# The attention stage ahead of two projection layers, with its queues, its tensor work and its copies in another order

### What is the reference?

```python
# attention in chunks of 32 queries: 4 batches, 8 heads, 768 positions, width 64
for c in range(nc):
    q_c = q[:, :, 32*c : 32*c + 32]
    k_ctx = k[:, :, l_start:r_end]          # 16 positions left, 8 right, cut at the ends
    k_full = concatenate([mem_k, k_ctx])    # 8 memory keys ahead
    scores = scale * q_c @ k_full.T
    a = exp(scores - max(scores))
    a = a / (sum(a) + 1e-9)
    out[:, :, chunk] = a @ v_full
x = out.reshape(3072, 512)
# first layer pair
h = x @ w_in;   g = h - tanh(h);                        x = g @ w_out   # 512 -> 2048 -> 512
# second layer pair
h = x @ w_in2;  g = max(h, 0) + alpha * min(h, 0);      y = g @ w_out2
```

### Which lines change?

TensorE runs the `mix` of a unit one turn later, behind the `turn_prob` of the next. ScalarE takes the turned probabilities two units behind the exponentials and the result three units behind, where both were one unit behind. The queue issues the stage's loads ahead of the stores of the summed weights, and the small load of alpha comes last; VectorE negates alpha at the end of block 1 and not in unit 2. There are seven buffers each for q/k and v, where there were eight and five. The splits of x and of the first weights move towards the end of the stage, and 8 weight units are loaded in it, not 12. `window_at` begins at step 10, not 8, in the blocks after the first.

```diff
--- before.py
+++ after.py
@@ -27,7 +27,7 @@
 QW = QB + KEYS
 NU = NJ // 2
 LEAD = 3
-QR, VR, PR = 8, 5, 4
+QR, VR, PR = 7, 7, 4
 MASKED = 1.0e30
 
 
@@ -67,7 +67,7 @@
 
 JOBS0 = 5
 
-FIRST = 12
+FIRST = 8
 
 
 def window_layout(q, k, v, mem_k, mem_v):
@@ -219,7 +219,7 @@
 
 def window_at(b, v):
 
-    return 50 * v // (BW - 1) if b == 0 else 8 + 48 * v // (BW - 1)
+    return 50 * v // (BW - 1) if b == 0 else 10 + 46 * v // (BW - 1)
 
 
 def windows_due(b, k, lag):
@@ -559,36 +559,36 @@
             load_qk(0)
             load_qk(1)
             load_v(0)
+            load_qk(2)
             load_job(0)
-            load_qk(2)
             load_v(1)
             load_qk(3)
+            load_v(2)
             load_job(1)
-            load_v(2)
             load_qk(4)
             load_v(3)
             load_qk(5)
             load_job(2)
             load_v(4)
             load_qk(6)
-            load_qk(7)
-            sp.dma_start(alpha_sb[:, :], alpha[:, :]).then_inc(alpha_in, 16)
-            store_job(0)
             load_v(5)
             load_job(3)
+            load_qk(7)
+            load_v(6)
             load_job(4)
+            load_v(7)
+            load_unit(0)
+            store_job(0)
+            for n in range(1, 7):
+                load_unit(n)
+            store_job(1)
+            load_unit(7)
             load_job(5)
-            store_job(1)
-            load_v(6)
-            for n in range(4):
-                load_unit(n)
             store_job(2)
-            load_v(7)
-            for n in range(4, FIRST):
-                load_unit(n)
             store_job(3)
+            first_windows(0)
             store_job(4)
-            first_windows(0)
+            sp.dma_start(alpha_sb[:, :], alpha[:, :]).then_inc(alpha_in, 16)
 
             for b in range(BLOCKS):
                 for p in range(PB):
@@ -827,11 +827,13 @@
             for u in range(LEAD):
                 scores(u)
             pe.wait_ge(ident_ready, 2)
-            for u in range(BU):
-                turn_prob(u)
+            for u in range(BU + 1):
+                if u < BU:
+                    turn_prob(u)
                 if u + LEAD < BU:
                     scores(u + LEAD)
-                mix(u)
+                if u >= 1:
+                    mix(u - 1)
             pe.wait_ge(masked, masks(BU - 1))
             pe.wait_ge(rcp_ready, BU)
             pe.wait_ge(probT_ready, BU)
@@ -973,8 +975,7 @@
                 normalize(u)
                 if 1 <= u <= JOBS0:
                     job_sums(u - 1)
-                if u >= BU - 3:
-                    weights_low(FIRST // 3 * (u - BU + 3), FIRST // 3 * (u - BU + 4))
+            weights_low(0, FIRST)
 
             n = FIRST
             for b in range(BLOCKS):
@@ -1164,19 +1165,22 @@
                 take_u2(b, 0)
                 high(b, 0, 1)
 
-            for u in range(BU + 1):
+            for u in range(BU + 3):
                 if u < BU:
                     exps(u)
-                if u >= 1:
-                    take_probT(u - 1)
-                if u in (5, 6, 7):
-                    for i in {5: (1, 2, 3), 6: (5, 6), 7: (4, 7)}[u]:
+                if 2 <= u < BU + 2:
+                    take_probT(u - 2)
+                if u >= 3:
+                    take_x(u - 3)
+                if u == BU - 1:
+                    for i in (1, 2, 3):
                         x_high(act, 0, i, 0)
-                if u >= 1:
-                    take_x(u - 1)
-                if u >= BU - 3 and u < BU:
-                    weights_high(FIRST // 3 * (u - BU + 4))
-            for i in (1, 2, 3, 5, 6, 4, 7):
+                if u == BU:
+                    for i in (5, 6, 4, 7):
+                        x_high(act, 0, i, 0)
+                if u == BU + 1:
+                    weights_high(FIRST)
+            for i in (1, 5, 2, 6, 4, 7, 3):
                 x_high(act, 0, i, 1)
 
             open_block(0)
@@ -1434,23 +1438,18 @@
                     mask_max(u)
                 if u >= 1:
                     inverse_sum(u - 1)
-                if u == 2:
-                    dve.wait_ge(alpha_in, 16)
-                    dve.tensor_scalar(nalpha[:, :], alpha_sb[:, :], -1.0, None, ALU.mult).then_inc(nalpha_ready, 1)
-                if u == 5:
-                    for t in (1, 2, 4, 3):
+                if u >= BU - 1:
+                    for t in {BU - 1: (1, 2), BU: (4, 3)}[u]:
                         x_sum(dve, 0, t, 0)
-                if u in (6, 7):
-                    for i in {6: (1, 5, 2), 7: (6, 7, 4, 3)}[u]:
-                        x_low(dve, 0, i, 0)
-            for t in (1, 2, 4):
+            for i in (1, 2, 3, 5, 6, 4, 7):
+                x_low(dve, 0, i, 0)
+            for t, i in ((1, 1), (2, 5), (4, 2)):
                 x_sum(dve, 0, t, 1)
-            for i in (1, 5, 2, 6):
                 x_low(dve, 0, i, 1)
+            x_low(dve, 0, 6, 1)
             x_sum(dve, 0, 3, 1)
             for i in (7, 4, 3):
                 x_low(dve, 0, i, 1)
-            dve.wait_ge(nalpha_ready, 1)
 
             open_block(0)
             for b in range(BLOCKS):
@@ -1513,6 +1512,10 @@
                             x_low(dve, b + 1, {0: 1, 2: 2, 4: 6, 6: 5}[p])
                         if more and i == 4 and p in (0, 2, 4):
                             x_low(dve, b + 1, {0: 7, 2: 4, 4: 3}[p])
+                if b == 1:
+                    dve.wait_ge(alpha_in, 16)
+                    dve.tensor_scalar(nalpha[:, :], alpha_sb[:, :], -1.0, None, ALU.mult).then_inc(nalpha_ready, 1)
+                    dve.wait_ge(nalpha_ready, 1)
                 if more:
                     open_block(b + 1)
                 else:
```

### What does the profiler show before the change?

How to read it: one execution, slowest core, us unless ns; L and a number is a source line. 1 busy time by engine, 2 the same in 40 slices (tenths; PEclk the granted TensorE clock), 3 DMA queues, 4 the chain that set the end, 5 groups by cost and what they waited for, 6 DMA issues and landing times.

```text
span 1116.7 us, 18361 instructions
## 1 busy us (share of the span) xinstructions
PE 1045.0 (94%) x5760; PEld 840.7 (75%) x5760; DVE 841.2 (75%) x1285; ACT 715.1 (64%) x1357; POOL 508.8 (46%) x558
## 2 busy tenths in 40 slices
PE   5449999989989999999999999999999999999998
PEld 4437777866767778888888888876688888888886
DVE  3637778879578786957759858879768869588784
ACT  3545666558456555956659577776477777577763
POOL 2554888503768750079930655400765302656100
PEclk9759999999999999999999999999999999999999
DMA  9724787695677788767697443375443486433673
GB/s 312 235 67 138 225 258 235 222 289 174 196 235 223 235 277 238 227 199 220 211 293 222 134 156 95 95 245 184 141 152 98 146 264 199 152 99 104 193 212 105
DMA packets 191535, 215.17 MB, mean 193 GB/s; under 512 B 19152, under 2 KB 166608, under 8 KB 191440
## 3 DMA queue, kind: packets, MB, share of 16 engines
q1 hardware_dynamic: 191440, 213.99, 61.9%
HBM read 167.78 MB, written 46.14 MB: 192 GB/s over the span
## 4 chain that ended last, share of the span: by engine, by line
PE 76%; DVE 7%; POOL 6%; DMA 4%; ACT 2%; issue 2%; SPq 2%; ACTq 0%; DVEq 0%
PE ps L735 24%; PE ps L736 23%; PE ps L737 23%; POOL wr L965 4%; PE ps L694 2%; DMA alpha_sb<-in_alpha 2%; DVE hl L1398 2%; PE ps L717 2%; DMA wraw<-w_scr 2%; PE ps L706 1%; DVE xraw L925 1%; DVE wr L1318 1%; SPq L549 1%; PE ps L666 1%; DVE s L1387 1%
## 5 line engine op out<-in xcount | busy, mean ns | idle before, releaser
L965 POOL TENSOR_TENSOR wr<-wraw,wr 128x256 fp32r<-128x256 f32 x384 | 363.5, 974 | 460.1 <-ACT wr L1073 458.7
L1398 DVE TENSOR_TENSOR hl<-s,hl 128x512 fp32r<-128x512 f32 x336 | 233.9, 711 | 67.1 <-ACT hl L1147 66.2
L735 PE MATMUL ps<-xs,wr 128*128 128x512 f32 x672 | 271.1, 403 | 10.0 <-POOL wr L965 5.5
L735 PE MATMUL ps<-hl,wr 128*128 128x512 f32 x672 | 266.9, 397 | 10.8 <-DVE hl L1398 6.7
L736 PE MATMUL ps<-xs,wr 128*128 128x512 f32 x672 | 264.0, 393 | 0.0
L737 PE MATMUL ps<-xs,wr 128*128 128x512 f32 x672 | 263.8, 393 | 0.0
L737 PE MATMUL ps<-hl,wr 128*128 128x512 f32 x672 | 262.5, 391 | 0.0
L736 PE MATMUL ps<-hl,wr 128*128 128x512 f32 x672 | 262.3, 390 | 0.0
L1073 ACT CAST wr<-wraw 128x512 fp32r<-128x512 f32 (+1 forms) x356 | 207.7, 596 | 71.7 <-DMA wraw<-w_scr 50.5
L1147 ACT CAST hl<-s 128x512 fp32r<-128x512 f32 x336 | 201.6, 622 | 44.8 <-PE ps L737 43.4
L735 PEld LDWEIGHTS ps<-hl,wr 128*128 128x128 f32 x672 | 126.3, 188 | 51.0 <-issue 25.1
(11 more groups left out here) (68 smaller groups left out, 1118.2 us busy)
## 6 DMA issues: line engine op xcount, KB each, us to landing
wraw<-w_scr SPq DMA_DIRECT2D x384, 128.0 KB, 2.7
wraw<-in_w SPq DMA_DIRECT2D x288, 128.0 KB, 2.3
wr<-l_scr SPq DMA_DIRECT2D x192, 128.0 KB, 2.8
quarter<-in_w SPq DMA_DIRECT2D x36, 512.0 KB, 4.7
w_scr<-quarter SPq DMA_DIRECT2D x32, 512.0 KB, 4.3
l_scr<-wr SPq DMA_DIRECT2D x96, 128.0 KB, 2.2
wqk<-in_qk SPq DMA_DIRECT2D x32, 320.0 KB, 3.2
wv<-in_v SPq DMA_DIRECT2D x32, 192.0 KB, 3.9
```

The costliest lines, as they stand in the source:

```text
L735: pe.matmul(ps, w_hi, x_hi_, start=first, stop=False, skip_group_check=True)
L965: pool.tensor_tensor(wr[:, n % WR, LO, :], wraw[:, n % WR, LO, :], wr[:, n % WR, HI, :].bitcast(F32), ALU.subtract).then_inc(w_lo, 1)
L1398: dve.tensor_tensor(hl[:, m % HR, LO, :], src[:, :], hl[:, m % HR, HI, :].bitcast(F32), ALU.subtract).then_inc(g_lo, 1)
```

### What were the times without the change?

| what | value |
|---|---|
| median of 3 executions | 1118.34 us (1113.84 to 1118.75) |
| time of the profiled execution | 1118.49 us |
| span of that execution | 1116.7 us |
| granted TensorE clock, mean over the span | 0.974 |
| TensorE matmul busy | 1045.0 us, 94% |
| VectorE busy | 841.2 us, 75% |
| ScalarE busy | 715.1 us, 64% |
| GpSimd busy | 508.8 us, 46% |
| DMA, data queue | 213.99 MB, 61.9% of 16 engines' span |

### What did the forecast say?

The prediction took the first stage to hold back the projections, with TensorE nearly always busy afterwards. It took 10 us for alpha and 13 us for late units, 23 us, off 1118.3 us: 1095 us, range 1083 to 1106 us.

### Faster or slower?

New time over old: 0.9748, so faster.

| | before | after |
|---|---|---|
| median of 4 executions | 1116.28 us | 1088.9 us (1086.3 to 1090.4) |
| ratio of the times, 95% interval | 1 | 0.9748 [0.9727, 0.9769] |
| profiled execution: time, span | 1118.49 us, 1116.7 us | 1087.64 us, 1085.8 us |
| start of the first product of the projections | 84.98 us | 55.64 us |
| last store of y of block 0 starts being issued | 298.95 us | 270.88 us |

What follows compares the result with a forecast made beforehand.

Steps and rivals of the forecast that it cites:

- what it gives up comes off the end: First stage: projections wait for its end, then TensorE is nearly always busy, so time saved there shortens the whole run.
- the loads would take alpha's place: First stage: with alpha last, loads limit instead of VectorE's wait; 10 of its 14.66 us credited.
- the last tile, which the sum had at 28 us: First stage's loads: 9.7 MB wanted up to the last q/k tile, taking 28 us at 349 GB/s.
- a serial round, 10.3 us apart: Late units of the first stage: one serial round over all engines, turns 10.3 us apart, no engine full.
- the lagging copies would break: Late units of the first stage: with the copies lagging, a unit should take about 6 us.
- a load at the end of the stage: End of the first stage: splits of x pile up there, counted with one more unit of drain in the 6 us.
- about three units would save 4.3 us each: Late units of the first stage: about three go from 10.3 to about 6 us, saving 13 us.
- TensorE at its low clock: Late units of the first stage: about 6 us each, since TensorE may still have the low clock.
- 23 us come off: Whole kernel: the alpha wait's 10 us and the late units' 13 us take 1118.3 us to 1095 us.
- the first product starts at 62 us: Start of the projections: first product at about 62 us, where it was at 84.98 us.
- the alpha term: First stage: 10 us credited of VectorE's 14.66 us wait for the alpha load.
- late stores of the summed weights could give all of it back in block 0: Block 0: TensorE waits for weights queued last and returns all 23 us, for 1119 us; within 0.5% had chance 0.04.

### Why was the prediction right in its size, and where its steps failed?

The main cause of the 28.1 us is the wait for alpha, which is about half of them; most of the rest came from shorter rounds of the late attention units and from a later start of the attention in block 1. A load of 8 KB stood in the one queue behind the big loads and landed 21.1 us after its issue; VectorE, which also makes the masks and the sums of every unit, waited 14.66 us for it although nothing needed alpha before block 3. With alpha alone moved in the kernel before, the time fell from 1118.0 to 1104.0 us (14.1 us by the ratio); with alpha alone put back into the kernel after, it rose by 16.7 us.

- **That the first stage ends the wait of everything behind it, so what it gives up comes off the end.** Right. The first product came 29.3 us earlier, 28.1 us were left behind block 0, and at the end of the program the two spans were 30.9 us apart.
- **That the loads would take alpha's place, so that only 10 of 14.66 us count.** This term was too small. The alpha wait alone was worth 14.1 to 16.7 us, and the turn of unit 4 came 14.4 us earlier. From 20 to 30 us the queue moved 347 GB/s as it had moved 349 before, but the scores of later units had their tiles: after the first tile (4.57 us) no wait of TensorE for a load is left that matters. Bytes until the last tile were counted rightly, but the last tile, which the sum had at 28 us, was not what its scores waited for: they ran at 34.25 us, behind the work of the other engines.
- **That the late units ran as a serial round, 10.3 us apart, which the lagging copies would break.** The round was there and it was broken, but not by the lag alone, as the forecast had it. With the lags alone put back, the turns were 4.9 to 5.3 us apart and the kernel lost 5.4 us; with the placing of the splits of x in high and low parts put back too, they were 8.7 to 9.7 us apart and it lost 7.7 us more. In the old placing VectorE ran four sums of halves of x ahead of one mask and, in the rounds behind it, the low parts of x between two units and waited 4.92 us for the high parts, which ScalarE made only behind the copy of the unit in flight; the mask of the next unit stood behind that wait. Whether the lag would have broken the round with the splits in their old places was not tried. The forecast named the splits only as a load at the end of the stage.
- **That about three units would save 4.3 us each, 13 us in all.** The sum of both parts, 5.4 + 7.7 = 13.1 us, is what was forecast, but that is luck in part, as its terms were not: the turns of the late units came 3.6 to 5.3 us apart and not 6, the last three rounds took 12.9 us where they had taken 28.5 (15.6 us less), and the way from the last turn to the first product, with the splits piled up there, grew only by 0.7 us. The limit of the rounds is now GpSimd, with one division and four sums of quarters every 4.53 us, and not TensorE at its low clock, which was granted 0.83 to 1.00 from 20 to 50 us.
- **That 23 us come off, and that the first product starts at 62 us.** It started at 55.64 us and 28.1 us came off. Beside the alpha term, which was too small, the forecast left out the step at which the attention begins in block 1 (10 in place of 8). With it alone put back the kernel took 1094.2 us, 6.6 us more by the ratio: TensorE stood 3.31 us for the q/k tile of the first attention and then ran at half clock (0.50, which is 1.2 GHz) for at least 4 us; with the step two later the wait was 0.64 us and the clock 1.00. In the three kernels that begin at step 8, the kernel before among them, this wait was 3.3 to 3.4 us and block 1 took 194.7 to 196.7 us; in four kernels that begin at step 10 it was 0.5 to 1.9 us and block 1 took 190.9 to 193.5 us. The Trainium skill, "TensorE: Matmul & The Clock Gate", section "What's actually happening", says that the gate is set by how busy TensorE has been recently and that the throttled state is the default. The trace agrees: the granted clock was 1.00 from 284 to 286 us and 0.53 from 286 to 288 us, and TensorE stood from 283.65 to 286.96 us.
- **That late stores of the summed weights could give all of it back in block 0.** They did not. The lead lost 1.3 us between the first product and the stores of block 0. With the old queue's order, the old buffers and the 12 first weights put back on top of the old steps of block 1, the time was only 1.8 us higher by the ratios, less than the runs can tell apart.

The four losses, 16.7 + 5.4 + 7.7 + 6.6 us, each measured on the kernel after (the 7.7 us with the lags put back already), add up to 36.4 us and not to 28.1 us. The runs do not settle why. Part of it is scatter: with the steps of block 1 put back, the first product was at 57.48 us, 1.8 us later, although the first stage was the same program. In block 1 itself the traces give the steps 5.3 us (191.4 against 196.7 us). With the old placing of the splits and no lag, the new queue order, buffers, first weights and steps together brought only 1.0 us over alpha moved alone (0.9865 against 0.9874, within the scatter), where the steps alone are worth 6.6 us in the kernel after. Block 1 was shorter there too (191.0 against 194.7 us in the kernel before). Why the time shows so little of it stays open, and the new queue order was not tried by itself.

### What carries over to other kernels?

Here a load of 8 KB behind big ones in the one queue landed 21.1 us after its issue, and the engine that waited for it did none of the work written behind that wait: put such a load, and above all its first use, where it is needed. When a pipeline runs as a serial round, look at what the late engine has between two units: a piece of another job that waits for a second engine can tie the units together, and moving it away broke the round here even with the copies left close. And when a stage is moved, look at the first use of each transfer behind it; here a wait of 3.31 us for one tile was followed by some 4 us at a granted clock of 0.50.

### What did the runs show of the hardware?

The same VectorE sum of two halves of x (128 x 512) has two durations. After the change VectorE made three of the last four while GpSimd split the first weights, and one when it had ended. VectorE's timeline and then GpSimd's:

```profile
...
53.09 1.27 DVE L927 TENSOR_TENSOR xraw<-xraw 128x512 f32<-128x512 f32 x1 [3.11 <-ACT xraw L1031]
...
57.69 1.21 DVE L927 TENSOR_TENSOR xraw<-xraw 128x512 f32<-128x512 f32 x1
...
60.22 0.69 DVE L927 TENSOR_TENSOR xraw<-xraw 128x512 f32<-128x512 f32 x1
...
```

```profile
...
51.04 7.32 POOL L967 TENSOR_TENSOR wr<-wraw,wr 128x256 fp32r<-128x256 f32 x8 [7.14 <-ACT wr L1074]
```

It took 1.21 to 1.27 us while GpSimd ran (51.04 to 58.36 us) and 0.69 us after. In the kernel before, four of these sums took 4.56 us beside GpSimd's sums of weight quarters, and three took 2.28 us when GpSimd stood:

```profile
...
47.71 4.56 DVE L925 TENSOR_TENSOR xraw<-xraw 128x512 f32<-128x512 f32 x4 [1.63 <-ACT xraw L1030]
...
81.95 2.28 DVE L925 TENSOR_TENSOR xraw<-xraw 128x512 f32<-128x512 f32 x3 [7.38 <-ACT xraw L1030]
...
```

The Trainium skill, "SBUF — State Buffer", section "SBUF: two separate sides", says that a VectorE instruction with two SBUF inputs and a GpSimd instruction that reads SBUF take turns on a port pair that one holds for a whole instruction. These rows agree in the durations, and show no port. So the change, which puts the split of the 8 first weights at one place behind the last division, puts it beside the last sums of x: the three sums cost 0.5 to 0.6 us more each. That this is part of the 1.3 us of lead lost behind the first product was not tested.
